# Order of work around the opening of a fused gated attention and two MLPs: sums, tile loads, shippings and scalings moved

## The edit

The sum of unit 2 comes ahead of the first step, and everything that hangs on it one step earlier; `w_out` tiles are turned from step 3 on instead of step 4; rounding of `w_in` by ScalarE covers four tiles instead of five and begins one step earlier, and the logs and sums of units 4 and 5 move later. SyncE issues tiles 4 to 7 between the shippings of block 0 and before the last, and the gates of units 8 and 9 before the last four tiles; the last shipping of block 0 is issued by ScalarE. In the later blocks, scalings come one slot earlier: for odd units with their logs, sums and factors, for even ones alone.

```diff
-TURNS = {4: 1, 5: 2}
+TURNS = {3: 1, 4: 1, 5: 2}
-ROUNDED_AHEAD = range(3, 8)
+ROUNDED_AHEAD = range(3, 7)
@@ opening
-            beside = {0: [("cumulate", 2)], 1: [("factors", 2), ("cumulate", 3)],
-                      2: [("scale", 2), ("factors", 3), ("scale", 3)],
-                      3: [("round_in", 3), ("round_in", 4), ("logs", 4)],
-                      4: [("round_in", 5), ("round_in", 6), ("logs", 5)],
-                      5: [("round_in", 7), ("cumulate", 4)]}
+            yield "cumulate", 2
+            beside = {0: [("factors", 2), ("cumulate", 3)], 1: [("scale", 2), ("factors", 3), ("scale", 3)],
+                      2: [("round_in", 3)], 3: [("round_in", 4), ("round_in", 5)], 4: [("round_in", 6)],
+                      5: [("logs", 4)]}
...
             yield from settle(STEPS - 1)
-            yield "cumulate", 5
+            yield "cumulate", 4
             while f < FRONT_TURNS:
...
                     yield "factors", 4
+                    yield "logs", 5
                     yield "scale", 4
+                    yield "cumulate", 5
@@ schedule
-                start = first[m // 2] - (4 if m % 2 else 8) if m > 7 else m - 6
+                start = first[m // 2] - (5 if m % 2 else 8) if m > 7 else m - 6
                 for i, what in enumerate(("logs", "cumulate", "factors", "scale")):
-                    later = 3 if what == "scale" and m % 2 == 0 and m > 7 else 0
+                    later = 2 if what == "scale" and m % 2 == 0 and m > 7 else 0
@@ SyncE's order (ship(t, hp) becomes ship(sp, t, hp), its body unchanged)
             for m in (4, 5):
                 load_gates(m)
+            load_out_tile(WIN)
             for m in (4, 5):
                 load_keys(m)
             for hp in range(2):
-                ship(0, hp)
+                ship(sp, 0, hp)
+            load_out_tile(WIN + 1)
             for m in (4, 5):
                 load_values(m)
-            for f in range(WIN, WIN + 3):
+            for f in (WIN + 2, WIN + 3):
                 load_out_tile(f)
-            for hp in (2, 3):
-                ship(0, hp)
+            ship(sp, 0, 2)
             for m in (6, 7):
                 load_gates(m)
-            for f in range(WIN + 3, WIN + 6):
-                load_out_tile(f)
             for m in (6, 7):
                 load_keys(m)
                 load_values(m)
-            for f in range(WIN + 6, FT):
+            for f in range(WIN + 4, WIN + 8):
                 load_out_tile(f)
-            for m in range(2 * PAIRS, 3 * PAIRS):
+            for m in (8, 9):
+                load_gates(m)
+            for f in range(WIN + 8, FT):
+                load_out_tile(f)
+            for m in (10, 11):
                 load_gates(m)
@@ ScalarE's walk of the schedule
+                elif what == "ship" and a == [0, 1]:
+                    ship(act, 0, PAIRS - 1)
```

More of the change, by code:

```diff
@@ L573, in store_rows, with ship @@
                 .then_inc((x2_stored if t < NB - 1 else x2_ended)[s], 16)
+        def ship(eng, t, hp):
+            eng.wait_ge(y_copied, last_step(t * PAIRS + hp) + 1)
+            reached(eng, x_lo_ready, (t - 1) * KT)
+            if t == 1:
+                eng.wait_ge(out_gated, FT // 4)
+            for h in range(2):
+                row = (2 * hp + h) * HD
+                done = 0
+                while done < HD:
+                    k, p = divmod(row + done, P)
+                    n = min(P - p, HD - done)
+                    eng.dma_start(xT[p:p + n, t % 2, k, :], y_pair[64 * h + done:64 * h + done + n, hp, :])\
+                        .then_inc(xt_in[hp], 16)
+                    done += n
         block = ctx.enter_context(nc.Block())
@@ L609, in load_out_tile @@
                 sp.dma_start(out_slots[f % WIN], w_out[f * P:(f + 1) * P, :]).then_inc(out_tile_in[f % WIN], 16)
[L611 to L626, removed]
             for m in range(2):
@@ L669, in _ @@
                 for u in (m, m + 1):
-                    ship(*divmod(u, PAIRS))
+                    ship(sp, *divmod(u, PAIRS))
                 for u in later:
```

## The computation

```python
# attention with a gated state; q, k, v, f_logit: (4, 8, 768, 48)
f = 1.0 / (1.0 + np.exp(-f_logit))
for t in range(S):
    state = f[:, :, t, :, None] * state + np.einsum('bhd,bhe->bhde', k[:, :, t], v[:, :, t])
    y[:, :, t] = np.einsum('bhd,bhde->bhe', q[:, :, t], state)
x = y.transpose(0, 2, 1, 3).reshape(B * S, H * D)          # 3072 x 384
# first MLP, 384 -> 2048 -> 384
h = x @ w_in
x = np.maximum(0.01 * h, h) @ w_out
# second MLP: 8 experts with room for 384 tokens each, taken in the order of their logits
logits = x @ w_gate
# every token is assigned to one expert; then, for each expert e
out[mask] = np.maximum(x[mask] @ w1[e], 0.0) @ w2[e]
```

## The kernel as it stood

| what | value |
|---|---|
| median of 3 runs | 873.22 us (872.58 to 875.96) |
| the profiled execution: its own time | 871.95 us |
| its span in the profile | 870.2 us |
| mean granted TensorE clock | 0.983 |
| TensorE busy | 829.2 us (95%) |
| VectorE / ScalarE / GpSimd busy | 476.7 / 359.4 / 226.2 us |
| TensorE in the chain that ended last | 84% |
| stretch 0 to 20 / 20 to 40 / 40 to 60 / 60 to 80 us: TensorE busy | 13.35 / 15.72 / 15.63 / 16.24 us |
| the same stretches: granted clock | 0.83 / 1.00 / 0.83 / 0.83 |
| stretch 200 to 300 us: TensorE busy | 97.87 us |

### Its profile

How to read it: one execution, slowest core, us unless ns; L and a number is a source line. 1 busy time by engine, 2 the same in 40 slices (tenths; PEclk the granted TensorE clock), 3 DMA queues, 4 the chain that set the end, 5 groups by cost and what they waited for, 6 DMA issues and landing times.

```text
span 870.2 us, 16571 instructions
## 1 busy us (share of the span) xinstructions
PE 829.2 (95%) x6417; PEld 758.2 (87%) x6417; DVE 476.7 (55%) x1148; ACT 359.4 (41%) x743; POOL 226.2 (26%) x220
## 2 busy tenths in 40 slices
PE   6787999999999999999999999999999999999995
PEld 5676888878888888888999898999999999999995
DVE  7563667666666653646778877887812222222120
ACT  5544445544545533533323342332314445444431
POOL 5730000000000001210000000000025787777741
PEclk8988999999999999999999999999999999999998
DMA  8744444444454326555544544443234555545600
GB/s 232 212 133 125 127 142 141 141 142 141 150 158 152 129 83 218 177 168 144 167 136 137 156 127 124 143 121 114 64 111 154 163 159 167 172 137 164 195 30 27
DMA packets 59974, 123.68 MB, mean 142 GB/s; under 512 B 8336, under 2 KB 37392, under 8 KB 59904
## 3 DMA queue, kind: packets, MB, share of 16 engines
q1 hardware_dynamic: 49280, 80.55, 32.1%
q0 software_dynamic: 10368, 41.89, 13.2%
q10 hardware_dynamic: 256, 0.30, 0.1%
HBM read 83.37 MB, written 34.60 MB: 136 GB/s over the span
## 4 chain that ended last, share of the span: by engine, by line
PE 84%; DVE 8%; ACT 2%; issue 2%; DMA 1%; SPq 1%; POOL 0%; ACTq 0%; DVEq 0%
PE ps_h L1512 14%; PE ps_h L1514 12%; PE ps_h L1513 12%; PE ps_heads L1512 4%; PE ps_heads L1514 4%; PE ps_heads L1513 4%; PE ps_heads L1461 3%; PE ps_gate L1565 3%; PE ps_u L1512 3%; PE ps_gate L1512 3%; PE ps_u L1513 2%; PE ps_u L1514 2%; PE ps_gate L1514 2%; PE ps_gate L1513 2%; PE ps_k L1640 2%
## 5 line engine op out<-in xcount | busy, mean ns | idle before, releaser
L1512 PE MATMUL ps_h<-x_hi,w_hi 128*128 128x384 f32 x576 | 204.2, 355 | 2.4 <-DVE x_lo L1140 2.0
L1513 PE MATMUL ps_h<-x_lo,w_hi 128*128 128x384 f32 x576 | 195.5, 339 | 0.0
L1514 PE MATMUL ps_h<-x_hi,w_lo 128*128 128x384 f32 x576 | 195.4, 339 | 0.0
L1145 DVE TENSOR_TENSOR w_raw<-ps_h,w_raw 128x384 f32<-128x384 f32 x128 | 71.2, 556 | 114.7 <-ACT w_raw L948 113.3
L978 ACT ACTIVATE g_hi<-qk 128x384 fp32r<-128x384 f32 x128 | 67.1, 525 | 158.7 <-PE ps_h L1514 82.1
L1512 PEld LDWEIGHTS ps_h<-x_hi,w_hi 128*128 128x128 f32 x576 | 108.9, 189 | 27.0 <-issue 22.6
L781 POOL DMA_DIRECT2D g_kept<-w_raw x64 | 34.7, 542 | 308.5 <-DVE w_raw L1145 308.4
L1513 PEld LDWEIGHTS ps_h<-x_lo,w_hi 128*128 128x128 f32 x576 | 109.2, 190 | 0.0
L1514 PEld LDWEIGHTS ps_h<-x_hi,w_lo 128*128 128x128 f32 x576 | 109.0, 189 | 0.0
L948 ACT ACTIVATE w_raw<-ps_h 128x384 f32<-128x384 f32 x128 | 62.7, 490 | 111.0 <-PE ps_h L1514 106.9
L827 POOL TENSOR_TENSOR w_lo<-w_raw,w_hi 128x1536 fp32r<-128x1536 f32 x28 | 98.1, 3521 | 38.7 <-ACT w_hi L1022 38.6
(11 more groups left out here) (228 smaller groups left out, 1618.3 us busy)
## 6 DMA issues: line engine op xcount, KB each, us to landing
g_kept<-w_raw POOLq DMA_DIRECT2D x64, 384.0 KB, 3.0
qk<-g_kept SPq DMA_DIRECT2D x64, 384.0 KB, 3.3
w_raw<-w SPq DMA_DIRECT2D x32, 768.0 KB, 4.5
qk<-qkf SPq DMA_DIRECT2D x64, 144.0 KB, 3.2
vals<-v SPq DMA_DIRECT2D x32, 144.0 KB, 3.2
qk<-qkf SPq DMA_DIRECT2D x60, 72.0 KB, 2.1
x_rows<-cum_rel POOLq DMA_DIRECT2D x21, 192.0 KB, 4.2
xT<-y_pair SPq DMA_DIRECT2D x48, 72.0 KB, 2.8
```

Of the source, the lines that this page charges most:

```text
L1145: nc.vector.tensor_tensor(g_full[:, j % RING, :], ps_h[j % 2][:, 0:BLK], g_full[:, j % RING, :], ALU.max).then_inc(g_ready, 1)
L1512: nc.tensor.matmul(to, a_hi, b_hi, start=start, stop=False)
L1513: nc.tensor.matmul(to, a_hi, b_lo, start=False, stop=False)
L1514: last = nc.tensor.matmul(to, a_lo, b_hi, start=False, stop=stop)
```

## Forecast, written ahead of the run

The prediction took TensorE to bound the kernel, so only its standing still could pay: 5.5 us in the opening, 4.5 us at the stall near 66 us and 5 us in later blocks, 15 us in sum, to 858 us (range 852.5 to 865 us).

## Measured

The edit saved 2.5% of the run time.

| what | before | after |
|---|---|---|
| median of 4 runs | 872.9 us (872.25 to 875.96) | 853.3 us (850.95 to 854.27) |
| ratio after / before | | 0.9752, 95% interval 0.973 to 0.9774 |
| profiled execution: own time / span | 871.95 / 870.2 us | 854.27 / 852.5 us |
| mean granted TensorE clock | 0.983 | 0.985 |
| TensorE busy | 829.2 us (95%) | 822.7 us (96%) |

The two medians are 19.6 us apart. The ratio on record, 0.9752, is 21.6 us of 872.9, and beside 874.81 us, the median of 18 later executions of the kernel before, the 853.3 us are 21.5 us less.

A forecast was written before the change was run, and what follows sets the result against it.

The forecast's parts named there:

- three places: Where TensorE stands still: the opening (5.5 us), the stall near 66 us (4.5 us), the later blocks (5 us).
- Later blocks: Third place: twelve waits of about 0.6 us, 7.2 us, for late scalings; one slot earlier they are ready, saving 5 us.
- the discount: Later blocks: 5 us counted of 7.2 us, since VectorE may hold up an up product now and then.
- The stall near 66 us: Second place: gates of unit 8 issued earlier remove TensorE's 3.5 us wait and some slow clock, 4.5 us.
- The opening: First place, before block 0's first product: earlier tile, shared shipping, earlier sums and scalings save 5.5 us.
- The limit that was named: Opening: VectorE becomes the limit, with unit 5's sum and scaling before the splits of x; hence 5.5 us, not the whole.
- The way to the other side: ScalarE and VectorE hold the opening back by its gain; earlier scalings block VectorE, 0.7 us a group; about 876 us.

## Review

### Why the prediction was right in direction and too small in size

The forecast was 858 us, 15 us less, from three places where TensorE stood still. Measured were 853.3 us and a ratio of 0.9752, which is 21.6 us of the 872.9 us before. The median lies at the low end of the range (852.5 to 865 us); put on the 873.22 us that the forecast started from, the ratio gives 851.6 us, just below it. The main cause of the outcome is that each of the three places gave what TensorE lost there: 9.5 us in the waits for scaled keys of the later blocks, 6.8 us at the stall near 66 us, and 5 to 6 us in the opening. Nothing took it back later: behind slot 127, the kernel before has 476.8 us left of its span, the changed one 476.6 us. The three places were named rightly. What failed is the size of two of the three terms, and one part of the reason given for the third.

**Later blocks, 5 us forecast, 9.5 us found: the term that was mis-sized most.** The step was: 7.2 us in twelve waits of about 0.6 us for scalings that end just too late, of which 5 us would be won. With the scalings alone moved one slot earlier, the stretch from slot 11 to 127, the later blocks, shrank by 9.52 us (9.84 us with the full change), and the kernel by 0.9%. Two things were wrong. The size of a wait was taken from the matmul rows, which count from the end of a pipelined product: 0.53 us at 94.28 us, where 0.86 us passed between starts and 0.18 us were needed. The weight loads' own idle time before the keys, 10.7 us in the twelve waits from 92 to 340 us, was the better measure. (The matmul rows show 7.0 us in eleven waits there; the twelfth of the forecast, 0.28 us at 69.66 us, belongs to the stall.) And the discount, for VectorE holding back an up product now and then, was for something that hardly came: TensorE waited 0.3 us in all for VectorE's pass over a product after the change, 0.2 us before. The mechanism was right: after the change one wait for scaled keys is left, the kernel's first, of 3.3 us.

**The stall near 66 us, 4.5 us forecast, 6.8 us found.** The step was that ScalarE stood for the gates of unit 8, queued behind tiles that waited for TensorE itself. With only these gates moved, ScalarE's idle time there was gone, slot 3 to 11 took 27.70 us instead of 34.53 us, and the kernel 0.9918 of its time. Only the price of the slow clock was too small: the wait of 3.5 us was counted in full and the slow stretch behind it with 1 us, but 6.83 - 3.5 leaves 3.3 us for it. In that stretch products started every 0.32 us instead of 0.17 us, at a granted clock of 0.50, the lower of the two levels. Three other traces have the same stall, of 3.2 to 3.5 us: where the mean granted clock of 66 to 86 us was 0.91, the stretch took 2.0 us beyond the stall, at 0.83 it was 3.3 us, and at 0.74 in two traces 4.3 and 4.4 us. The size of this term is in part chance, then: it follows how long the clock stayed low in the execution that was traced.

**The opening, 5.5 us forecast, 5.2 and 5.8 us found.** With the opening alone changed the kernel took 0.994 of its time (5.2 us less, with 2.8 to 7.7 us as the interval); with everything but the opening changed it took 0.9819, against 0.9752 with everything, which leaves 5.8 us. So the term was right within what these ratios can tell, though the two profiled executions of the pair show 1.0 us; those of the other kernels show that the same opening has its first product anywhere from 46.1 to 49.3 us. Part of the reason given was right too, the tile issued before the last shipping and the shipping shared with ScalarE: from the last step to the first product it went from between 12.0 and 13.1 us down to 10.5 us, also where only tiles and shippings had been changed (0.9959). The other part, that earlier sums and scalings take most of the 1.92 us wait for scaled keys at 23 us, failed in the traces. That wait went, but scalings 2 and 3 now stand in VectorE's order ahead of masks and state, and TensorE waited 1.39 us for the state instead, until 22.86 us where it had waited until 23.00 us. With the opening alone changed, the steps ended at 33.47 us, beside 33.32 us before, both with the full clock. What the moved sums give lies within the spread; it was not isolated. That the whole term came out near 5.5 us is therefore partly luck.

**The limit that was named, VectorE ahead of the splits**, was there: TensorE waited 3.8 us for the low part of x (2.0 us before), and VectorE ran without a break from 38.30 us into it. With the sum of unit 5 behind the splits instead, the first product came 0.8 us sooner after the last step, and the next keys waited 0.99 us for their scaling. What that order is worth for the whole kernel, one run does not show.

**The way to the other side**, a loss of as much as the opening gains, did not come about. Earlier scalings did not block VectorE on keys not yet loaded: after the change it has no wait for a load of keys in the whole span.

### What to carry to other kernels

Where the engine is full, size a recurring wait from start to start of its instructions, next to a place where the same pair runs without a wait, or from the weight loads' idle time; the idle time of pipelined matmuls leaves out what they would have overlapped. A queue that serves two engines in order should not hold one's input behind a load that waits for the other: moving four small loads ahead of a blocked one was worth 6.8 us. And before reading a microsecond out of a pair of traces, see how far the same code moves between executions: here the first product of one and the same opening started anywhere from 46.12 to 49.34 us, a spread of 3.2 us, about as much as the 3.4 us by which the changed opening moved its mean.

### What the runs showed of the hardware that was not expected

The same steps of the opening, from 24 to 28 us, ran at a granted clock of 1.00 in one execution and at 0.57 in another, and the wait just ahead does not tell them apart. With the old opening TensorE kept the full clock behind a wait of 1.92 us and lost it behind waits of 1.89 and 1.81 us; with the new one it kept it behind 1.09 us and lost it behind 1.39 us. It cost the old opening 1.5 us up to its last copy. The executions of one kernel differ in the same sense (870.6 to 876.81 us in 18 runs of before, and the slower of them have the lower mean clock: 0.984 at 870.6 us, 0.975 at 876.32 us). The Trainium skill, "TensorE: Matmul & The Clock Gate", section "What's actually happening", has the gate watch activity in a free-running way and calls the number of slow products run-variable. The traces agree that it varies: the same four microseconds held 59 matmul instructions in one execution of the old opening and 30 in another.

After the change, VectorE's scan of 112 x 384 took 0.95 us in the later blocks and also at 14.40 us, where GpSimd was busy 0.04 of 2 us, but 1.63 us at 34.42 us and 1.75 us at 40.27 us, beside GpSimd's splits of `w_in` (busy 1.92 of 2 us from 34 to 36 us). Multiplications of the opening stretched from 0.55 to as much as 1.35 us. No run took GpSimd's work away to show the cause. The Trainium skill, "Trainium Architecture — The Big Picture", section "What this means for kernel authors", says that VectorE and GpSimd contend for a shared port pair under an exclusive lock; these durations fit it.
